# Reordering the next batch's attention around w_out, and one matmul for the two parts of v, in a fused attention and gated-MLP kernel

## The chip, the core and the metric

The kernel runs on one core of one Trainium2 chip. The metric is the device time of one execution in microseconds (us); less is better. A core has five engines that run their own programs and meet at semaphores: TensorE (PE: matmuls and transposes, into PSUM), VectorE (DVE), ScalarE (ACT), GpSimd (POOL) and SyncE (SP), which here issues DMAs. PSUM has 8 banks of 128 partitions x 512 f32 numbers. Every engine works through its program in order, so an instruction that waits holds all that stand behind it.

## The reference, cut to what matters

Three blocks follow one another, for 8 batches of 576 tokens. The attention is linear: no score matrix is made, k and v give a 64x64 matrix kv per head.

```
q_s = softmax(q over the 64 numbers of a head)          # 8 batches, 8 heads, 576 tokens, 64
k_s = softmax(k over the 576 tokens)
kv  = einsum('bhsd,bhse->bhde', k_s, v)
x   = einsum('bhsd,bhde->bhse', q_s, kv)                # heads side by side: 576 x 512
h = gelu(x @ w_in); u, v = halves(h)                    # 576 x 512 each
gated = u * (w_sg @ layernorm(v) + b_sg)
x = x + gated @ w_out
u = x + (V.T @ U.T applied over the tokens)             # rank 32
out = u + relu(u @ w_ch1) @ w_ch2                       # 512 -> 2048 -> 512
```

## The kernel before, in words

**Numbers in two parts.** Every f32 operand is split: its hi part is the number rounded to fp32r, written by ScalarE (functions that end in _h or _hi_), and its lo part is the rest, number - hi, written by GpSimd or VectorE (_l or _lo_). A product of two such operands is three matmuls: hi x hi, hi x lo and lo x hi.

**Stages.** Some 64 us load and split weights and make batch 0's x. Then a loop over the 8 batches runs to some 600 us. Pass b computes batch b's u half of w_in, gating, w_out and the rank-32 mixing, and between these pieces prepares batch n = b + 1: its k, q, kv and x, and its v half of w_in. The last pass prepares nothing. The rest, up to 1436 us, is the last block (w_ch1 and w_ch2) and is not touched.

**Heads in pairs.** Each batch has four pairs p = 0 to 3 of heads, 128 columns wide. Tokens lie on partitions, in TT = 5 tiles of 128 (the fifth holds 64 tokens; for q, k and v it is loaded twice, once per half of the partitions). The buffers of k, q and v hold two pairs: pair 2 comes into the place of pair 0, pair 3 into that of pair 1. So SP (load_pairs, L499) loads k and v of pair 2 once kv of pair 0 is done, and q of pair 2 once qT of pair 0 is done. A load of k or q is four DMA issues; one of v is three, since v_full is laid out by head.

**What is done with a pair** (the names stand in the order of the code, with their lines):
- k: k_max (L1819, VectorE: the maximum over the five tiles), kmax_T (L640, TensorE: transposes that of two pairs), k_colmax (L1824, VectorE), kmax_B (L651, TensorE: spreads the maximum over the partitions, PSUM bank 6), k_sub (L1828, VectorE), k_exp (L1165, ScalarE: exp twice, to k_hi and k_full), k_lo_ (L1611, GpSimd).
- v: v_hi_ (L1170, ScalarE), v_lo_ (L1607, GpSimd), v_4 (L1174, ScalarE: puts the fifth tile's lo into the lower half of its hi).
- kv (L658, TensorE): 14 matmuls over the five tiles. v_hi carries two columns of ones, so that the sum of k comes out in column 128. kv_inv (L1838, VectorE: 1 over that sum), kv_h (L1179, ScalarE: kv_hi = psum x kinv, two pieces of 64x64), kv_l (L1846, VectorE: kv_lo = psum x kinv - kv_hi, two pieces of 64x64).
- q: q_max (L1859, VectorE), q_sub (L1615, GpSimd), q_exp (L1188, ScalarE), q_sum (L1863, VectorE: a sum and two small steps), q_mul (L1621, GpSimd), qT (L683, TensorE: five transposes), qT_h (L1192, ScalarE), qT_l (L1874, VectorE).
- x (L692, TensorE: x^T of pair m from kv and qT, six matmuls), x_h (L1197, ScalarE), x_l (L1879, VectorE).

**What batch b does around it.** gating(b, m) (L758) makes four slabs of the token mixing; gate (L1937, VectorE) scales them and multiplies them with u, in g_full; g_h (L1225, ScalarE) and g_l (L1637, GpSimd, slabs 0 to 2) or g_l3 (L1946, VectorE, slab 3) split it. y_t(b, m) (L782, TensorE) adds x and gated @ w_out; its matmuls are those of three (L731), which moves 288 columns at a time. y_t(b, 0) takes the slabs kk = 0 to 3 in turn and waits for each slab's split. y_t_out (L1237, ScalarE) copies the result to us; y (L811) transposes it for the mixing, y_h (L1229, ScalarE) and y_l (L1950, VectorE) split that, t1 (L820) and mix (L832) use it. kv of pair p waits for kv_l of an earlier pair (its PSUM place), y(b, 0) for y_t_out(b, 3), qT(n, 3) for y_l(b, 1), x(n, 0) for qT_l(n, 2), x(n, 1) for qT_l(n, 3), x(n, 2) also for kv_l(n, 3), and x(n, 3) for x_l(n, 0).

**The order** is written out by hand, once per engine, in the functions batch of TensorE (L1007), ScalarE (L1409), GpSimd (L1743) and VectorE (L2083). TensorE's, from the gating on:

```
gating 0, gating 1, kv(n,0), gating 2, kv(n,1), gating 3, qT(n,0), y_t 0, kmax_T(n,1), y_t 1,
qT(n,1), kmax_B(n,1), y_t 2, y_t 3, kv(n,2), y 0, y 1, qT(n,2), y 2, kv(n,3), qT(n,3), y 3, y 4,
x(n,0) to x(n,3), t1, then the v half of n with the mixing of b between
```

Of the kernel before, what the change touches and what calls it, by code (L numbers as in the profile page):

```python
# [152 lines left out]
def fused_block(nc, q, k, v, w_in, g_ln, w_sg, b_sg, w_out, U, V, w_ch1, w_ch2, scratch, out):  # L153
    ctx = ExitStack()
    with ctx:
# [97 lines left out]
        v_full0, _ = place("v_full0", [P, 2, 2, TT, DH], F32, y_at + 2 * ring_bytes)  # L253
        v_lo0, _ = place("v_lo0", [P, 2, 2, TT, DH], F32R, y_at + 2 * ring_bytes)
        q_full0, _ = place("q_full0", [P, 2, TT, P], F32, y_at + 3 * ring_bytes)
        v_hi0, _ = place("v_hi0", [P, 2, TT, P + 2], F32R, y_at + 4 * ring_bytes)
        assert y_at + 4 * ring_bytes + 4 * 2 * TT * (P + 2) <= small_at and end4 == at[0]
# [1993 lines left out]
```

## Time and profile before

| what | value |
|---|---|
| median of 3 runs | 1439.6 us (1439.22 to 1439.81) |
| the profiled execution's own time | 1437.76 us |
| its span, first to last instruction | 1435.9 us |
| granted TensorE clock, mean | 0.997 of full speed |
| TensorE busy | 1389.5 us, 97% of the span |
| VectorE busy | 929.4 us, 65% |
| GpSimd busy | 698.7 us, 49% |
| ScalarE busy | 676.7 us, 47% |
| DMA, mean over the span | 75 GB/s |

The times of the runs are device times; the span lies inside the profiled execution's own time. Matmuls overlap in the pipeline of TensorE, so the durations of single matmuls add up to more than the time they take; the distance from the start of one to the start of the next is the pitch at which they go. A time on a row is counted from the span's start. In a timeline, equal instructions that follow one another are merged, with their count behind x; a bracket at the end of a row tells how long the engine was idle before it and what ended that. Names there are buffers: psum is any PSUM bank, and copies that go through one helper share its line (L1163 for ScalarE, L1602 for GpSimd, L1872 for VectorE).

### The profile page before, as it was taken

To read this page: it belongs to the slowest core of one execution; us is meant where nothing else is said; L and a number is where in the kernel's file an instruction comes from. 1 tells how busy PE (TensorE), PEld (TensorE's weight loads), DVE (VectorE), ACT (ScalarE), POOL (GpSimd) and SP (SyncE) were. 2 spreads that over 40 slices of the span, in tenths; PEclk is the share of its full clock that TensorE was granted. 3 is DMA by queue.
4 is the path that set the end of the run, shared out by engine and by line. 5 is a ranking of instruction groups with operands and counts; after the bars stand their busy time and mean duration, and the time that the engine had idled before them with its cause. 6 is when DMAs were issued, how large, how long until landed. Compare 5 with 4: busy or idle time off the path is not lost.

```text
span 1435.9 us, 20744 instructions
## 1 busy us (share of the span) xinstructions
PE 1389.5 (97%) x7673; PEld 1216.5 (85%) x7673; DVE 929.4 (65%) x1463; ACT 676.7 (47%) x1124; POOL 698.7 (49%) x504
## 2 busy tenths in 40 slices
PE   5999999999999999998999999999999999999997
PEld 4898989899898989897888888888888888888886
DVE  6776868686877769573345555845666555755554
ACT  5755555565555555543344333543354333543332
POOL 6674736364463647342374445633555345634320
PEclk9999999999999999999999999999999999999999
DMA  8323131313223231031431322142111411112111
GB/s 218 95 56 89 47 90 35 79 37 80 62 55 88 54 89 46 29 102 48 156 107 44 134 60 59 45 145 75 55 34 59 176 35 53 60 45 102 60 44 59
DMA packets 177470, 107.87 MB, mean 75 GB/s; under 512 B 105280, under 2 KB 154560, under 8 KB 176384
## 3 DMA queue, kind: packets, MB, share of 16 engines
q1 hardware_dynamic: 173376, 106.05, 25.5%
q10 hardware_dynamic: 4032, 0.98, 0.3%
q8 instruction: 40, 0.66, 0.2%
q14 instruction: 22, 0.18, 0.0%
HBM read 88.12 MB, written 18.87 MB: 75 GB/s over the span
## 4 chain that ended last, share of the span: by engine, by line
PE 67%; DVE 17%; POOL 7%; ACT 4%; issue 3%; ACTq 1%; DMA 0%; DVEq 0%; SPq 0%; POOLq 0%
PE psum L980 9%; PE psum L982 9%; PE psum L981 9%; PE psum L914 7%; PE psum L917 7%; PE psum L916 7%; PE psum L738 5%; POOL us L1644 2%; DVE g_full L1944 2%; DVE kmx L1821 2%; POOL q_full L1617 1%; DVE tmp_u L1940 1%; DVE tmp_u L1928 1%; DVE vn_full L1921 1%; PE psum L726 1%
## 5 line engine op out<-in xcount | busy, mean ns | idle before, releaser
L1602 POOL TENSOR_TENSOR w_lo<-w_full,w_hi 128x768 fp32r<-128x768 f32 (+1 forms) x72 | 177.5, 2468 | 159.9 <-ACT w_hi L1163 159.1
L2081 DVE TENSOR_TENSOR r_buf<-psum,r_buf 128x512 f32<-128x512 f32 x260 | 178.8, 689 | 79.8 <-PE psum L982 72.8
L980 PE MATMUL psum<-hid_hi,w_hi 128*128 128x512 f32 x576 | 225.4, 391 | 0.2 <-DVE hid_lo L2053 0.2
L982 PE MATMUL psum<-hid_hi,w_lo 128*128 128x512 f32 x576 | 224.3, 389 | 0.0
L981 PE MATMUL psum<-hid_lo,w_hi 128*128 128x512 f32 x576 | 224.1, 389 | 0.0
L1163 ACT ACTIVATE hid_full<-psum 128x512 f32<-128x512 f32 x128 | 76.6, 598 | 232.2 <-PE psum L917 232.2
L914 PE MATMUL psum<-ub_hi,w_hi 128*128 128x512 f32 x448 | 176.2, 393 | 0.0
L917 PE MATMUL psum<-ub_hi,w_lo 128*128 128x512 f32 x448 | 174.5, 390 | 0.0
L916 PE MATMUL psum<-ub_lo,w_hi 128*128 128x512 f32 x448 | 174.4, 389 | 0.0
L1390 ACT ACTIVATE hid_hi<-hid_full 128x512 fp32r<-128x512 f32 x128 | 79.5, 630 | 145.4 <-DVE hid_full L2071 118.3
L2053 DVE SCALAR_TENSOR_TENSOR hid_lo<-hid_full,hid_hi 128x512 fp32r<-128x512 f32 x128 | 92.0, 720 | 58.2 <-ACT hid_hi L1390 58.1
L982 PEld LDWEIGHTS psum<-hid_hi,w_lo 128*128 128x128 f32 x576 | 108.1, 188 | 22.8
L980 PEld LDWEIGHTS psum<-hid_hi,w_hi 128*128 128x128 f32 x576 | 108.1, 188 | 22.6 <-issue 0.6
L981 PEld LDWEIGHTS psum<-hid_lo,w_hi 128*128 128x128 f32 x576 | 108.2, 188 | 22.2
L1690 POOL TENSOR_TENSOR w_full<-w_a,w_full 128x256 f32<-128x256 f32 x32 | 26.0, 812 | 191.9 <-DMA w_a<-in_moe_w_ch 191.9
L1163 ACT ACTIVATE w_hi<-w_full 128x1024 fp32r<-128x1024 f32 (+1 forms) x112 | 107.3, 990 | 0.1
L1644 POOL TENSOR_TENSOR us<-tmp_u,us 128x576 f32<-128x576 f32 x32 | 45.3, 1435 | 127.2 <-ACT tmp_u L1163 127.2
L914 PEld LDWEIGHTS psum<-ub_hi,w_hi 128*128 128x128 f32 x448 | 84.1, 188 | 18.1 <-DVE hid_full L2065 1.3
L917 PEld LDWEIGHTS psum<-ub_hi,w_lo 128*128 128x128 f32 x448 | 84.1, 188 | 17.7
L916 PEld LDWEIGHTS psum<-ub_lo,w_hi 128*128 128x128 f32 x448 | 84.2, 188 | 16.9
L1872 DVE TENSOR_TENSOR w_lo<-w_full,w_hi 128x1024 fp32r<-128x1024 f32 x40 | 63.6, 1591 | 8.5 <-ACT w_hi L1163 8.5
L1602 POOL TENSOR_TENSOR v_lo<-v_full,v_hi 128x640 fp32r<-128x640 f32 x32 | 53.4, 1671 | 30.7 <-ACT v_hi L1163 30.7
(172 smaller groups left out, 3389.6 us busy)
## 6 DMA issues: line engine op xcount, KB each, us to landing
w_full<-in_moe_w_ch SPq DMA_DIRECT2D x40, 512.0 KB, 3.7
w_full<-in_moe_w_ch SPq DMA_DIRECT2D x40, 256.0 KB, 2.7
v_full<-in_v SPq DMA_DIRECT2D x32, 256.0 KB, 2.8
u_scratch<-us SPq DMA_DIRECT2D x32, 256.0 KB, 2.1
r_buf<-u_scratch SPq DMA_DIRECT2D x16, 512.0 KB, 8.6
out_dram<-obuf SPq DMA_DIRECT2D x8, 1024.0 KB, 6.6
k_full<-in_k SPq DMA_DIRECT2D x62, 128.0 KB, 2.7
q_full<-in_q SPq DMA_DIRECT2D x60, 128.0 KB, 2.7
```

What stands on the lines that cost most here:

```text
L914: mm(o, w1_hi[:, s, a, c], ub_hi[:, bo, kk], start=(start and kk == 0), stop=False, skip_group_check=True)
L916: mm(o, w1_hi[:, s, a, c], ub_lo[:, bo, kk], start=False, stop=False, skip_group_check=True)
L917: r = mm(o, w1_lo[:, s, a, c], ub_hi[:, bo, kk], start=False, stop=(kk == 1), skip_group_check=True)
L980: mm(o, w2_hi[:, s, r, wc], hid_hi[:, s, r, ch], start=(fresh and r == 0), stop=False)
L981: mm(o, w2_hi[:, s, r, wc], hid_lo[:, s, r, ch], start=False, stop=False)
L982: last = mm(o, w2_lo[:, s, r, wc], hid_hi[:, s, r, ch], start=False, stop=(full and r == 1))
L1163: return nc.scalar.activation(o, i, ACT.Copy)
L1390: nc.scalar.activation(hid_hi[:, g % 2, t // 2, t % 2], hid_full[:, g % 2, t // 2, t % 2], ACT.Relu).then_inc(hh_ready.sem, 1)
L1602: return nc.gpsimd.tensor_tensor(o, a, hi.bitcast(F32), ALU.subtract)
L1644: nc.gpsimd.tensor_tensor(us[:, m], tmp_u[:, m % 2], us[:, m], ALU.add).then_inc(us_ready.sem, 1)
L2053: ve.scalar_tensor_tensor(out=hid_lo[:, s, r, ch], in0=hid_full[:, s, r, ch], scalar=0.0, in1=hid_hi[:, s, r, ch].bitcast(F32), op0=ALU.ma ...
L2081: ve.tensor_tensor(r[:, n, ch, :], psum[:, n, :], r[:, n, ch, :], ALU.add).then_inc(e_ready.sem, 1)
```

## The change

**One matmul for the two parts of v.** v's two parts now lie side by side in one buffer v_both (two parts, five tiles, 130 columns), v_full in the place of the second. For the tiles 0 to 3, k_hi streams both parts in one matmul of 260 columns, the hi part to columns 0 to 129 of the PSUM bank and the lo part to columns 130 to 259; so these four tiles take two matmuls instead of three, and kv takes 10 instead of 14. kv_hi is rounded from the first half alone. VectorE's kv_l makes kv_w = first half x kinv - kv_hi (one operation of 128x128), waits for it, and adds the second half x kinv (two pieces of 64x64, as before). A load of v is four DMA issues, as one of k.

**New order.** kmax_T(n, 1) moves into y_t(b, 1), behind its first slab; x(n, 0) moves ahead of y(b, 3). On VectorE, k_max(n, 2) moves ahead of gate(b, 2), kv_l of pairs 0 and 1 behind the next gate, k_max(n, 3) behind g_l3, q_max(n, 2) ahead of the k_subs, qT_l(n, 1) behind them, kv_l(n, 2) ahead of y_l(b, 0), and kv_l(n, 3) ahead of qT_l(n, 3). On ScalarE, q_exp(n, 2) moves ahead of the k_exps, kv_h(n, 2) ahead of y_h(b, 0), kv_h(n, 3) ahead of qT_h(n, 3), and x_h(n, 0) ahead of y_h(b, 3). On GpSimd, k_lo_(n, 2) and q_mul(n, 2) move ahead of q_sub(n, 3).

```diff
-        v_full, o = place("v_full", [P, 2, 2, TT, DH])
-        v_lo, _ = place("v_lo", [P, 2, 2, TT, DH], F32R, o)
-        v_hi, _ = place("v_hi", [P, 2, TT, P + 2], F32R)
+        v_full, o = place("v_full", [P, 2, 2, TT, P + 2])
+        v_both, _ = place("v_both", [P, 2, 2, TT, P + 2], F32R, o)
+        kv_w, _ = place("kv_w", [P, P])
...
+        def kvp_both(b, p):
+            return psum[:, kv_bank(b, p), 0:2 * (P + 2)].rearrange("p (a n) -> p a n", a=2)
...
         def load_v(queue, b, p):
-            queue.dma_start(d[:, :, 0:4], v[b, 2 * p:2 * p + 2, 0:SM, :].rearrange("h (p j) d -> p h j d", j=4)
-                              ).then_inc(landed, 16)
+            load_full(queue, d, v, landed, b, p)
             load_rest(queue, d, v, landed, b, p, 2)
...
                 for j in range(TT):
-                    mm(o, kh[:, j], vh[:, j], start=(j == 0), stop=False, skip_group_check=True)
                     if j < 4:
-                        mm(o[:, 0:P], kh[:, j], vl[:, :, j, :], start=False, stop=False, skip_group_check=True)
+                        mm(kvp_both(b, p), kh[:, j], vb[:, :, j, :], start=(j == 0), stop=False,
+                           skip_group_check=True)
+                    else:
+                        mm(o, kh[:, j], vh[:, j], start=False, stop=False, skip_group_check=True)
                     last = mm(o, kl[:, j], vh[:, j], start=False, stop=(j == 4), skip_group_check=True)
...
# TensorE, batch
                 y_t(b, 0)
-                if not last:
-                    kmax_T(n, 1)
-                y_t(b, 1)
+                y_t(b, 1, None if last else lambda: kmax_T(n, 1))
...
                     qT(n, 3, (yl_ready.sem, yl_ready.done(b, 1)))
+                    x(n, 0)
                 for i in range(3, TT):
                     y(b, i)
...
# ScalarE, batch
                     qT_h(n, 1)
+                    q_exp(n, 2)
                     k_exp(n, 2)
                     k_exp(n, 3)
...
-                    q_exp(n, 2)
                     q_exp(n, 3)
                 y_t_out(b, 3, first)
+                if not last:
+                    kv_h(n, 2)
                 y_h(b, 0)
-                if not last:
-                    kv_h(n, 2)
...
+                    kv_h(n, 3)
                     qT_h(n, 3)
-                    kv_h(n, 3)
+                    x_h(n, 0)
...
# GpSimd, batch
                     q_sub(n, 2)
+                    k_lo_(n, 2)
+                    q_mul(n, 2)
                     q_sub(n, 3)
-                    k_lo_(n, 2)
                     k_lo_(n, 3)
-                    q_mul(n, 2)
...
# VectorE
             def kv_l(b, p):
-                o = kvp(b, p)
+                o = kvp_both(b, p)
                 dve.wait_ge(kvh_ready.sem, kvh_ready.done(b, p))
+                ve.scalar_tensor_tensor(out=kv_w[:, :], in0=o[:, 0, 0:P], scalar=kinv[:, p:p + 1],
+                                        in1=kv_hi[:, p].bitcast(F32), op0=ALU.mult, op1=ALU.subtract
+                                        ).then_inc(kvw_ready.sem, 1)
+                dve.wait_ge(kvw_ready.sem, kvw_ready.done(b, p))
                 for h in range(2):
                     r = slice(h * DH, (h + 1) * DH)
-                    last = ve.scalar_tensor_tensor(out=kv_lo[r, p, r], in0=o[r, r], scalar=kinv[r, p:p + 1],
-                                                   in1=kv_hi[r, p, r].bitcast(F32), op0=ALU.mult, op1=ALU.subtract)
+                    last = ve.scalar_tensor_tensor(out=kv_lo[r, p, r], in0=o[r, 1, r], scalar=kinv[r, p:p + 1],
+                                                   in1=kv_w[r, r], op0=ALU.mult, op1=ALU.add)
...
# VectorE, batch
                     kv_inv(n, 0)
+                    k_max(n, 2)
+                gate(b, 2)
+                if not last:
                     kv_l(n, 0)
-                gate(b, 2)
-                if not last:
                     kv_inv(n, 1)
-                    kv_l(n, 1)
-                    k_max(n, 2)
...
                 gate(b, 3)
                 if not last:
-                    k_max(n, 3)
+                    kv_l(n, 1)
                 g_l3(b)
...
+                    k_max(n, 3)
                     qT_l(n, 0)
                     k_colmax(n, 1)
-                    qT_l(n, 1)
+                    q_max(n, 2)
...
                     k_sub(n, 2)
                     k_sub(n, 3)
-                    q_max(n, 2)
+                    qT_l(n, 1)
+                    q_sum(n, 2)
                     q_max(n, 3)
-                    q_sum(n, 2)
                     q_sum(n, 3)
                     kv_inv(n, 2)
+                    kv_l(n, 2)
                 y_l(b, 0)
-                if not last:
-                    kv_l(n, 2)
                 y_l(b, 1)
...
                     kv_inv(n, 3)
+                    kv_l(n, 3)
                     qT_l(n, 3)
-                    kv_l(n, 3)
                     x_l(n, 0)
```

## Rows read from the trace of the kernel before

**Rows 1.** Window table, one pass: length, busy time of PE, PEld, DVE, ACT, POOL, clock, DMA share.

```profile
283.88:362.83 78.95, 77.04 (x530) 72.21 (x530) 60.07 (x108) 43.92 (x81) 40.89 (x32) 1.00 0.25 64
```

**Rows 2.** Timeline of TensorE in that pass: start, length, instruction. First and last of kv(n,0).

```profile
319.77 0.25 PE L677 MATMUL psum<-v_hi,k_hi 128*128 128x130 f32 x1
...
321.20 0.28 PE L680 MATMUL psum<-v_hi,k_lo 128*128 128x130 f32 x1
```

**Rows 3.** The same timeline: y_t(b,0), kv(n,2), kv(n,3), x(n,1) and x(n,3).

```profile
333.29 0.43 PE L738 MATMUL psum<-g_lo,wout_hi 128*128 128x288 f32 x2
333.56 0.42 PE L738 MATMUL psum<-g_hi,wout_lo 128*128 128x288 f32 x2
334.72 0.53 PE L738 MATMUL psum<-g_hi,wout_hi 128*128 128x288 f32 x2 [0.73 <-ACT g_hi L1163]
...
335.85 0.53 PE L804 MATMUL psum<-g_lo,wout_hi 128*128 128x288 f32 x2 [0.33 <-DVE g_lo L1872]
...
348.32 0.43 PE L738 MATMUL psum<-g_hi,wout_lo 128*128 128x288 f32 x2
348.93 0.33 PE L677 MATMUL psum<-v_hi,k_hi 128*128 128x130 f32 x1 [0.18 <-POOL k_lo L1602]
...
353.07 0.33 PE L677 MATMUL psum<-v_hi,k_hi 128*128 128x130 f32 x1 [0.21 <-DVE kv_lo L1852]
...
357.20 0.56 PE L713 MATMUL psum<-qT_hi,kv_hi 128*128 128x320 f32 x2
...
359.59 0.53 PE L713 MATMUL psum<-qT_hi,kv_hi 128*128 128x320 f32 x2 [0.37 <-DVE xT_lo L1872]
```

**Rows 4.** Timeline of VectorE, same pass: kv_inv(n,0), gate(b,2), k_max(n,2), g_l3(b).

```profile
324.54 0.16 DVE L1844 RECIPROCAL kinv<-ksum 128x1 f32<-128x1 f32 x1
...
326.33 0.82 DVE L1940 SCALAR_TENSOR_TENSOR tmp_u<-psum,gh,bias_h 128x576 f32<-128x576 f32 x1
327.18 1.77 DVE L1944 TENSOR_TENSOR g_full<-g_full,tmp_u 128x576 f32<-128x576 f32 x1
...
330.97 1.34 DVE L1821 TENSOR_REDUCE kmx<-k_full 128x128 f32<-128x640 f32 x1
...
335.04 0.75 DVE L1872 TENSOR_TENSOR g_lo<-g_full,g_hi 128x576 fp32r<-128x576 f32 x1
```

**Rows 5.** Timeline of GpSimd, same pass: g_l(b,0) and g_l(b,1); k_lo_(n,2) and k_lo_(n,3).

```profile
325.52 2.81 POOL L1602 TENSOR_TENSOR g_lo<-g_full,g_hi 128x576 fp32r<-128x576 f32 x2
...
347.30 3.09 POOL L1602 TENSOR_TENSOR k_lo<-k_full,k_hi 128x640 fp32r<-128x640 f32 x2
```

**Rows 6.** Groups by line and shape, VectorE, same pass: busy us, mean ns | idle before.

```profile
L1872 DVE TENSOR_TENSOR qT_lo<-psum,qT_hi 128x128 fp32r<-128x128 f32 x4 | 1.1, 282 | 0.0
```

**Rows 7.** Timeline of VectorE, end of the pass: y_l(b,0), kv_l(n,2), kv_inv(n,3), qT_l(n,3), kv_l(n,3).

```profile
351.84 0.69 DVE L1872 TENSOR_TENSOR y_lo<-psum,y_hi 128x512 fp32r<-128x512 f32 x1 [0.74 <-ACT y_hi L1163]
352.44 0.57 DVE L1852 SCALAR_TENSOR_TENSOR kv_lo<-psum,kinv,kv_hi 64x64 fp32r<-64x64 f32 x2
...
355.05 0.15 DVE L1842 TENSOR_SCALAR ksum<-psum 128x1 f32<-128x1 f32 x1
...
356.25 0.89 DVE L1872 TENSOR_TENSOR qT_lo<-psum,qT_hi 128x512 fp32r<-128x512 f32 x2 [0.86 <-ACT qT_hi L1163]
357.06 0.57 DVE L1852 SCALAR_TENSOR_TENSOR kv_lo<-psum,kinv,kv_hi 64x64 fp32r<-64x64 f32 x2
```

**Rows 8.** Timeline of the DMA issues on SP, same pass: first two of k(n,2).

```profile
321.64 1.34 SPq L471 DMA_DIRECT2D k_full<-in_k  x2
```

**Rows 9.** View of the tile k_full, 319 to 346 us: from issue to landing.

```profile
DMA to landing us min/median/max: 2.1/2.5/2.7
```

**Rows 10.** Timeline of ScalarE, same pass: kv_h(n,3).

```profile
356.25 0.63 ACT L1185 ACTIVATE kv_hi<-psum,kinv 64x64 fp32r<-64x64 f32 x2
```

**Rows 11.** Timeline of TensorE, first pass: y_t(0,0), and the start of kv(1,2).

```profile
95.86 0.53 PE L738 MATMUL psum<-g_hi,wout_hi 128*128 128x288 f32 x2 [0.83 <-POOL g_lo L1602]
...
111.71 0.30 PE L677 MATMUL psum<-v_hi,k_hi 128*128 128x130 f32 x1 [1.62 <-issue]
```

More of the change, by code:

```diff
@@ L252, in fused_block @@
         k_hi0, _ = place("k_hi0", [P, 2, TT, P], F32R, y_at + ring_bytes)
[L253 to L257, printed above, removed]
+        q_full0, _ = place("q_full0", [P, 2, TT, P], F32, y_at + 2 * ring_bytes)
+        v_full0, _ = place("v_full0", [P, 2, 2, TT, P + 2], F32, y_at + 3 * ring_bytes)
+        v_both0, _ = place("v_both0", [P, 2, 2, TT, P + 2], F32R, y_at + 3 * ring_bytes)
+        assert y_at + 3 * ring_bytes + 4 * 2 * 2 * TT * (P + 2) <= small_at and end4 == at[0]
         end_a = at[0]
@@ L291, in vfull, with vboth, vhi @@
         def vfull(b, p):
-            return (v_full0 if is_early(b, p) else v_full)[:, p % 2]
+            return (v_full0 if is_early(b, p) else v_full)[:, p % 2, 1, :, 0:P]
+        def vboth(b, p):
+            return (v_both0 if is_early(b, p) else v_both)[:, p % 2]
+        def vhi(b, p):
+            return vboth(b, p)[:, 0]
         def vlo(b, p):
-            return (v_lo0 if is_early(b, p) else v_lo)[:, p % 2]
-        def vhi(b, p):
-            return (v_hi0 if is_early(b, p) else v_hi)[:, p % 2]
+            return vboth(b, p)[:, 1, :, 0:P]
         def qfull(b, p):
@@ L319, in fused_block, with kv_bank @@
         kmaxB = psum[:, 6, 2 * P:4 * P].rearrange("p (s n) -> p s n", s=2)
+        def kv_bank(b, p):
+            return 6 if p == (2 if is_first(b) else 1) else 7
         def kvp(b, p):
-            bank = 6 if p == (2 if is_first(b) else 1) else 7
-            return psum[:, bank, (p % 2) * 256:(p % 2) * 256 + P + 2]
+            return psum[:, kv_bank(b, p), 0:P + 2]
+        def kvp_both(b, p):
+            return psum[:, kv_bank(b, p), 0:2 * (P + 2)].rearrange("p (a n) -> p a n", a=2)
         def halves(t):
@@ L372, in fused_block @@
         kinv_ready = event("kinv_ready", 4)
+        kvw_ready = event("kvw_ready", 4)
         kvh_ready = event("kvh_ready", 4)
@@ L780, in gating, with y_t @@
                 last.then_inc(gate_done.sem, 1)
-            def y_t(b, m):
+            def y_t(b, m, inner=None):
                 if m == 0:
@@ L796, in y_t @@
                 for kk in range(KT):
+                    if kk == 1 and inner is not None:
+                        inner()
                     if m == 0 and kk < 3:
@@ L1052, in batch @@
                 if not last:
-                    for m in range(KT):
+                    for m in range(1, KT):
                         x(n, m, (yl_ready.sem, yl_ready.done(b, 2)) if m == 2 else None)
@@ L1487, in batch @@
                 if not last:
-                    for m in range(KT):
+                    for m in range(1, KT):
                         x_h(n, m)
@@ L2114, in batch @@
                     kv_inv(n, 0)
-                    kv_l(n, 0)
+                    k_max(n, 2)
                 gate(b, 2)
                 if not last:
+                    kv_l(n, 0)
                     kv_inv(n, 1)
-                    kv_l(n, 1)
-                    k_max(n, 2)
                 else:
@@ L2152, in batch @@
                     kv_inv(n, 3)
+                    kv_l(n, 3)
                     qT_l(n, 3)
-                    kv_l(n, 3)
                     x_l(n, 0)
                 y_l(b, 3)
+                y_l(b, 4)
                 if not last:
                     x_l(n, 1)
-                y_l(b, 4)
-                if not last:
                     x_l(n, 2)
```

23 lines of the change are left out of this document (12 added, 11 removed).

## The prediction

> **What bounds the kernel now.** I read the page first, then the window table, then the timelines of one pass of the batch loop, engine by engine. The pass from 283.88 to 362.83 us lasts 78.95 us, and TensorE is busy in 77.04 of them at the full granted clock, the upper of its two levels (2.4 GHz) [rows 1]. So a microsecond goes only by giving TensorE less to do or by removing one of its few waits. Seven of the eight batches prepare the next one and hold the changed code; the stage from 600 us on does not, and I leave it alone.
>
> Where TensorE has work it issues at a steady pitch: the 14 matmuls of one kv run from 319.77 to 321.20, that is 1.43 / 13 = 0.110 us each (ten of them 130 columns wide, four 128) [rows 2]; two matmuls of 288 columns take 333.56 - 333.29 = 0.27, so 0.133 each [rows 3]. Against this pitch the waits of the pass can be read as lost time. In y_t(0) the group due at 333.83 starts at 334.72 (g_h(3) of ScalarE), lost 0.89; four matmuls later, at 335.25, the next is due and starts at 335.85 (g_l3 of VectorE), lost 0.60. kv(n,2) is due at 348.59 and starts at 348.93, lost 0.34. kv(n,3) loses 0.21 and x(n,3) 0.37 by the trace's own idle figure [rows 3]. Together 2.4 us a pass.
>
> Why y_t(0) waits is seen on VectorE: gate(2) runs from 326.33 to 328.95, its product alone taking 1.77 [rows 4], because GpSimd's two g_l run from 325.52 to 328.33 [rows 5] and the product ends only 0.62 after them. Then come kv_inv(1), kv_l(1), 1.34 of k_max(2) from 330.97 on, gate(3), k_max(3), and g_l3 only at 335.04 [rows 4].
>
> **Part 1, the fused matmul.** Of 14 matmuls, 8 become 4 of 260 columns. Their pitch is not in the trace: below by 0.110 (130 columns), above by 0.133 (288). It is nearest to 288; 28 columns fewer at 2.4 GHz are 0.012, so 0.121. A kv then takes 4 x 0.121 + 6 x 0.110 = 1.14 instead of 1.54: 0.40 saved, 1.6 a pass; the ends give 1.4 and 1.8. TensorE being the bound, this is on the path where nothing else ends later.
> The Trainium skill's page "TensorE: Matmul & The Clock Gate", section "Back-to-back issue gap", puts an isolated matmul at N/2.4 + 2.5 ns, an estimate of 0.111 us for 260 columns, which would make this term 1.8; it gives 0.1225 for 288 columns, where the trace has 0.133, so I keep the rows' value.
>
> **Part 2, VectorE's third step in kv_l.** New is one 128x128 operation from PSUM and a wait for itself. Nearest row: the 128x128 subtraction from PSUM, 282 ns [rows 6]; with the wait 0.33. Bounds: 0.28, and 0.69 for one of 128x512 [rows 7]. kv_l takes 0.60 to the next instruction today (0.57 and 0.03 [rows 7]) and so goes to 0.93, four times a pass. The add takes the place of a subtract of equal size, at nothing.
>
> **Part 3, the gating stretch.** Up to kv_inv(0), which ends at 324.70 [rows 4], VectorE does what it did. Now k_max(2) follows at once. Its k load is issued on SP when kv(n,0) ends: at 321.64 before, at 321.25 now. Two issues take 1.34, so the fourth starts 2.0 after the first; k lands 2.1 to 2.7, mostly 2.5 after its issue [rows 8, 9]. So k(2) is there at 325.75 (at most 325.95), k_max(2) ends at 327.1, and gate(2)'s product still ends at 328.95, since GpSimd holds it: the 1.34 is free, as long as VectorE's part of gate(2) ahead of the product (0.85) is done by 328.3: 0.35 to spare. Then kv_l(0) 0.93 and kv_inv(1) 0.35 to 330.2; TensorE, 0.8 earlier by its two kv's, is done with gating(3) by then, so gate(3) starts at 330.2 and ends at 331.8 (its product behind GpSimd's g_l(2)); g_h(3) on ScalarE to 332.5; beside it kv_l(1) to 332.75; g_l3 (0.75 [rows 4]) to 333.65, with 0.15 for v_lo(2) on GpSimd. TensorE needs g_h(3) at 333.83 - 0.8 = 333.0 and g_l3 at 333.6. Of the 1.49 lost, 0.1 stays; bounds 0 and 1.1 (k(2) 1 us later).
> Next late is kmax_T(n,1), now inside y_t(1): k_max(3) comes after g_l3 and ends at 334.95, and TensorE asks at 335.4. Cover of 0.45; if it is gone, each further microsecond is TensorE's.
>
> **Part 4, k and q of the second pairs.** The v loads are four issues instead of three, so what is behind them on SP, v(2), k(3), v(3) and q(2), moves back by 0.67 per v load [rows 8], 1.3 for q(2), which lands at 337.2. q_max(2) waits for it, with k_sub(2) and k_sub(3) queued behind; but those need kmax_B, which TensorE issues after y_t(1), at 338.6. No cost. From there ScalarE does k_exp(2) to 341.6, and k_lo(2) (1.55 on GpSimd [rows 5]), now ahead of q_sub(3), is ready at 343.3; kv(n,2) is due at 346.6: its 0.34 goes. The price: q_sub(3) stands behind k_lo(2) and q_mul(2), so q_exp(3) ends at 346.85 and y_t_out(3), queued behind it on ScalarE, at 347.5. TensorE's y(0) needs that at 347.7: 0.2 to spare, the thinnest cover of the change.
>
> **Part 5, the tail.** Here VectorE decides. kv_h(2) is ready at about 349.1. Then, by the pitches of [rows 7]: kv_l(2) 0.93, y_l(0) 0.60, then y_l(1), qT_l(2) and y_l(2) 2.0, kv_inv(3) 0.35, ScalarE's kv_h(3) 0.70 (0.63 [rows 10] and the way there and back), kv_l(3) 0.93, qT_l(3) 0.81, together 6.3 to 355.45. TensorE can start kv(n,3) at 350.1, 0.5 late (0.2 before), does qT(3), x(0) and y(3), y(4) by 353.95, and needs qT_l(3) for x(1): a new wait of 1.5. Before, x(1) started at 357.20 [rows 3], almost without one, since qT_l(3) went ahead of kv_l(3). In exchange x(3) finds x_l(0) done: 0.4 back. So in the tail the 0.8 of kv(2) and kv(3) is given back.
>
> **Sum.** Per pass: kv 1.6, y_t(0) 1.4, kv(2) 0.34, x(3) 0.4, minus 0.3 at kv(3), minus 1.5 at x(1), plus 0.2 of small waits at qT(2): 2.1, 12.8 in six passes. In the first pass y_t(0) waits for GpSimd (0.83 at 95.86), so the first two kv's gain nothing; the 1.62 before kv(n,2) goes [rows 11]: 1.6. Ahead of the loop TensorE mostly waits and the kv's gain little; four more issues put the weights' loads 2.7 us back [rows 8] and kv_l is longer. Bounds: 1.6 gained (four kv's), 2.7 lost; I take 0.5 lost, near the middle, as both act on parts of one chain. In all 13.9. The profiled execution took 1437.76 (span 1435.9), 1.84 under the median of 1439.6, so 1437.76 becomes 1423.9, and the median **1425.7**. From no change a measurement can tell about 0.2%, 2.9 us.
>
> **The rivals.** (a) The tail does not bind: should kv_h(2) and the loads of VectorE come 1.5 earlier, the pass gains 3.6, in all 23 us: 1416. For it: waits of 0.2 to 0.4 are all that TensorE has in the tail today [rows 3]. Against it: VectorE goes from 351.84 to 355.05 without a gap there today [rows 7], and the change gives it more. (b) VectorE is held at k_max(2), now ahead of gate(2): if k(2) lands 1 us later than I have it, gate(2), gate(3), g_l3 and k_max(3) all move, y_t(0) keeps 1.1 of its wait, a pass gains 1.1: 1432; at 2 us later there is no difference left. Against it: k lands at most 2.7 after its issue in this stretch [rows 9]. (c) The slower side: GpSimd's new order holds y_t_out(3). Place: q_exp(3) ahead of it on ScalarE, fed by q_sum(2), q_mul(2), q_sub(3) in a row. Beyond its cover of 0.2 every microsecond is TensorE's; from 2.3 us late the kernel is slower than before, and at 3.3, two more GpSimd operations, by 1.0 in six passes: 1446. For it: VectorE's small q_sum steps are held while GpSimd runs, and here they meet k_lo(2). Against it: that hold is in my times once. (d) The change does not do what it says: a moving operand of two pieces runs at 0.22. Then the kv term is gone and the waits' gain of 0.5 a pass is left: 1436. Against it: today's v_lo operand is in two pieces too and keeps 0.110.
>
> **How the numbers follow.** Chances: forecast 0.52, (a) 0.18, (b) 0.16, (c) 0.09, (d) 0.05. Faster by over 0.2%: all of the forecast and (a), most of (b), half of (d): 0.84. Within: 0.07, the far end of (b) and (d). Slower: 0.09. The range takes the forecast with 0.9 to 3.6 us a pass and most of (a) and (b), leaving out (c) and the far ends: 1415 to 1434.
>
> **What would show it.** Right: the 260-column matmuls 0.12 apart; g_hi and g_lo gone from TensorE's waits in y_t(0); no wait for k_lo before kv(n,2); a new wait of 1 to 2 us for qT_lo before x(n,1); passes of about 76.8 us. Wrong: TensorE waiting for kmx inside y_t(1), for us before y(0), or VectorE waiting for k_full ahead of gate(2) for more than 1 us.

## The result, and the profile after

| | before | after |
|---|---|---|
| median of 4 runs each, us | 1439.41 (1437.71 to 1439.81) | 1428.22 (1426.15 to 1430.03) |
| ratio, with 95% interval | | 0.9924 (0.9907 to 0.9941) |
| the profiled execution / its span, us | 1437.76 / 1435.9 | 1429.15 / 1426.4 |
| granted TensorE clock, mean | 0.997 | 0.994 |

The change saves 11.2 us; 13.9 were forecast. The span can be cut at two places that both traces have: the first kmax_T inside the loop (batch 1, pairs 0 and 1), and the first matmul of t1 in each pass.

| stretch | before, us | after, us | difference |
|---|---|---|---|
| start to the first kmax_T of the loop | 63.26 | 65.25 | +2.0 |
| from there to t1 of pass 0 | 60.03 | 60.32 | +0.3 |
| t1 of pass 0 to t1 of pass 6 (a pass) | 474.49 (79.08) | 461.55 (76.92) | -12.9 |
| t1 of pass 6 to the end | 838.1 | 839.3 | +1.2 |

So the passes gave what was forecast, and each of the three other stretches got longer. First the passes. The window table of one pass, t1 to t1 (columns as in [rows 1]):

```profile
279.59:356.53 76.94, 74.95 (x517) 70.83 (x516) 61.22 (x113) 43.94 (x82) 40.53 (x32) 1.00 0.27 67
```

Cut in the same way (281.42 to 360.54), this pass took 79.12 us before, with TensorE busy in 77.21 and VectorE in 60.08. So VectorE does 1.1 us more and TensorE 2.3 less, in a pass that is 2.2 us shorter: TensorE still does nothing but work, apart from some 2 us of waits. The timeline of TensorE shows which (a number in brackets is idle time and what ended it): kv(n,0), slab 3 of y_t(b,0), kmax_T, the last matmul of kv(n,2) with y(b,0), kv(n,3) and x(n,1).

```profile
317.91 0.36 PE L687 MATMUL psum<-v_both,k_hi 128*128 128x260 f32 x1
...
318.17 0.33 PE L687 MATMUL psum<-v_both,k_hi 128*128 128x260 f32 x1
...
318.40 0.33 PE L687 MATMUL psum<-v_both,k_hi 128*128 128x260 f32 x1
...
318.98 0.28 PE L691 MATMUL psum<-v_both,k_lo 128*128 128x130 f32 x1
...
331.21 0.43 PE L749 MATMUL psum<-g_hi,wout_hi 128*128 128x288 f32 x2
331.48 0.43 PE L749 MATMUL psum<-g_hi,wout_lo 128*128 128x288 f32 x2
331.74 0.43 PE L817 MATMUL psum<-g_lo,wout_hi 128*128 128x288 f32 x2
...
333.34 0.38 PE L657 MATMUL psum<-ident,kmx 128*128 128x128 f32 x2
...
345.38 0.27 PE L691 MATMUL psum<-v_both,k_lo 128*128 128x130 f32 x1
345.64 1.06 PE L830 MATMUL psum<-ident,us 128*128 128x128 f32 x8
...
348.21 0.39 PE L687 MATMUL psum<-v_both,k_hi 128*128 128x260 f32 x1 [0.52 <-DVE kv_lo L1869]
...
353.78 0.56 PE L724 MATMUL psum<-qT_hi,kv_hi 128*128 128x320 f32 x2 [1.44 <-DVE qT_lo L1889]
```

A pair of 260 and 130 columns takes 0.23 us (318.40 - 318.17). Slab 3 of y_t(b,0) waits no longer, where [rows 3] lost 0.89 and 0.60. The waits ahead of kv(n,2) and x(n,3) are gone too. What is left is 0.52 before kv(n,3) and a new 1.44 before x(n,1); and y(b,0) starts 0.15 late, since kv(n,2) is through at 345.49, 0.11 behind the start of its last matmul. The timeline of VectorE in the same pass: kv_inv(n,0), k_max(n,2) and gate(b,2), kv_l(n,1), g_l3, k_max(n,3); then the tail.

```profile
322.46 0.16 DVE L1857 RECIPROCAL kinv<-ksum 128x1 f32<-128x1 f32 x1
323.92 1.34 DVE L1834 TENSOR_REDUCE kmx<-k_full 128x128 f32<-128x640 f32 x1 [1.29 <-DMA k_full<-in_k]
325.16 0.82 DVE L1957 SCALAR_TENSOR_TENSOR tmp_u<-psum,gh,bias_h 128x576 f32<-128x576 f32 x1
326.01 0.85 DVE L1961 TENSOR_TENSOR g_full<-g_full,tmp_u 128x576 f32<-128x576 f32 x1
...
329.63 0.34 DVE L1863 SCALAR_TENSOR_TENSOR kv_w<-psum,kinv,kv_hi 128x128 f32<-128x128 f32 x1
330.00 0.58 DVE L1869 SCALAR_TENSOR_TENSOR kv_lo<-psum,kinv,kv_w 64x64 fp32r<-64x64 f32 x2
330.61 0.98 DVE L1889 TENSOR_TENSOR g_lo<-g_full,g_hi 128x576 fp32r<-128x576 f32 x1
331.51 1.30 DVE L1834 TENSOR_REDUCE kmx<-k_full 128x128 f32<-128x640 f32 x1
...
350.97 0.17 DVE L1857 RECIPROCAL kinv<-ksum 128x1 f32<-128x1 f32 x1
351.84 0.35 DVE L1863 SCALAR_TENSOR_TENSOR kv_w<-psum,kinv,kv_hi 128x128 f32<-128x128 f32 x1 [0.70 <-ACT kv_hi L1197]
352.23 0.58 DVE L1869 SCALAR_TENSOR_TENSOR kv_lo<-psum,kinv,kv_w 64x64 fp32r<-64x64 f32 x2
352.84 0.89 DVE L1889 TENSOR_TENSOR qT_lo<-psum,qT_hi 128x512 fp32r<-128x512 f32 x2
```

Against [rows 4]: VectorE stands 1.29 for k(2), then makes k_max(2), and only then comes to gate(2)'s product, which now takes 0.85 instead of 1.77, as GpSimd's two g_l are nearly over by then (they run from 323.44 to 326.25). From the end of kv_inv(0) to the end of that product it is 4.24 us (322.62 to 326.86), and before it was 4.25. So the wait and k_max(2) fill the time in which VectorE before waited 1.01 for ScalarE's kv_hi(0), made kv_lo(0) and was held in the product. It also waited 1.15 for kv_hi(1) ahead of gate(3). Now kv_l of either pair stands behind a gate, and both waits for kv_hi are gone. VectorE before, kv_l(n,0) and kv_l(n,1):

```profile
325.71 0.58 DVE L1852 SCALAR_TENSOR_TENSOR kv_lo<-psum,kinv,kv_hi 64x64 fp32r<-64x64 f32 x2 [1.01 <-ACT kv_hi L1185]
...
330.36 0.58 DVE L1852 SCALAR_TENSOR_TENSOR kv_lo<-psum,kinv,kv_hi 64x64 fp32r<-64x64 f32 x2 [1.15 <-ACT kv_hi L1185]
```

In the tail VectorE stands idle for 0.70 between kinv and kv_w, until kv_hi(3) has come from ScalarE, and qT_lo(3), which TensorE asks for at 352.34 (353.78 - 1.44), starts only at 352.84.

Now the three other stretches. Ahead of the loop, VectorE's q_sum(0,3), and with it GpSimd: the kernel after, VectorE first.

```profile
33.58 2.38 DVE L1884 TENSOR_SCALAR qsume<-qsum 128x10 f32<-128x10 f32 x1
```

```profile
32.04 1.56 POOL L1615 TENSOR_TENSOR k_lo<-k_full,k_hi 128x640 fp32r<-128x640 f32 x1
33.56 2.36 POOL L1615 TENSOR_TENSOR win_lo<-win_full,win_hi 128x1024 fp32r<-128x1024 f32 x1
36.29 1.26 POOL L1636 TENSOR_TENSOR q_full<-q_full,qinv 128x640 f32<-128x640 f32 x1 [0.36 <-DVE qinv L1886]
```

A step on ten numbers per partition takes 2.38 us: it starts 0.02 behind win_lo and ends with it. Before the change it took 0.67, begun at 33.47, when win_lo started at 34.08. TensorE then waits 2.10 for q_full(3). But up to there nothing is lost against the kernel before: qT(0,3), behind that wait, starts at 37.69, and before the change at 37.81. The loss comes next. x(0,2), which waits for VectorE's xT_lo, starts at 39.36 instead of 38.93; and the same work from there on (x(0,2), x(0,3), the first twelve matmuls of 512 columns with w_in and five transposes) takes 7.76 us instead of 6.17, at a granted clock of 0.69 instead of 1.00. From its end to the first u half of the loop it is 14.9 us in both. Window table of that work, the kernel after and then the one before:

```profile
39.36:47.12 7.76, 7.76 (x30) 6.66 (x30) 3.28 (x7) 4.51 (x6) 1.76 (x2) 0.69 1.00 235
```

```profile
38.93:45.10 6.17, 5.72 (x29) 4.74 (x30) 2.94 (x6) 4.51 (x6) 1.78 (x2) 1.00 1.01 200
```

In the first pass, TensorE waits twice for GpSimd's g_lo, and behind the second wait its matmuls of 288 columns go at 0.24 (two in 0.48) instead of 0.133, from about 98.9 to 102.2; the granted clock in the window 98 to 103 is 0.66. Timeline of TensorE, and that window:

```profile
96.22 0.53 PE L749 MATMUL psum<-g_hi,wout_hi 128*128 128x288 f32 x2 [0.84 <-POOL g_lo L1615]
...
98.11 0.54 PE L749 MATMUL psum<-g_hi,wout_hi 128*128 128x288 f32 x2 [0.83 <-POOL g_lo L1615]
...
99.15 0.68 PE L749 MATMUL psum<-g_hi,wout_hi 128*128 128x288 f32 x2
99.63 0.68 PE L749 MATMUL psum<-g_hi,wout_lo 128*128 128x288 f32 x2
```

```profile
98.00:103.00 5.00, 4.89 (x25) 4.89 (x26) 2.37 (x4) 1.65 (x3) 2.71 (x3) 0.66 0.07 16
```

### The profile page after: what moved, and what is told of

Its sections match the earlier page's. It is cut to its first block, busy times and chain, and to the rows that moved or that the text cites. A ratio compares the mean times of both kernels' runs of the same rounds, so it can differ in the third digit from the quotient of the medians.

```text
span 1426.4 us, 20578 instructions
## 1 busy us (share of the span) xinstructions
PE 1376.7 (97%) x7545; PEld 1207.4 (85%) x7545; DVE 940.8 (66%) x1497; ACT 678.1 (48%) x1124; POOL 695.8 (49%) x504
## 4 chain that ended last, share of the span: by engine, by line
PE 84%; DVE 7%; POOL 4%; ACT 2%; issue 1%; SPq 1%; ACTq 1%; DMA 0%; DVEq 0%
PE psum L749 16%; PE psum L993 9%; PE psum L995 9%; PE psum L994 9%; PE psum L927 7%; PE psum L930 7%; PE psum L929 7%; PE psum L737 3%; PE psum L739 3%; PE psum L738 3%; PE psum L724 2%; DVE qT_lo L1889 1%; POOL q_full L1630 1%; PE psum L918 1%; PE psum L919 1%
## 5 line engine op out<-in xcount | busy, mean ns | idle before, releaser
L2078 DVE TENSOR_TENSOR hid_full<-psum,hid_full 128x512 f32<-128x512 f32 x32 | 22.1, 692 | 66.6 <-ACT hid_full L1175 66.6
```

## The experiments

All ran beside the kernel before, in three groups (e1 to e4, e5 to e8, e9 and e10), each kernel 4 to 11 times; a ratio is to the kernel before in the same group, whose medians were 1439.16, 1438.43 and 1439.61 us. The table cuts the one trace of each kernel as above; "a pass" is a sixth of the way from t1 of pass 0 to that of pass 6, "end" the rest of the span.

| kernel | median, us | ratio to before (95%) | first kmax_T | from there to t1 | a pass | end |
|---|---|---|---|---|---|---|
| e1 fused alone | 1439.77 | 1.0005 (0.9996 to 1.0014) | 64.78 | 59.35 | 79.08 | 839.5 |
| e2 order alone | 1429.07 | 0.9934 (0.9923 to 0.9946) | 63.24 | 58.64 | 77.67 | 839.6 |
| e3 after, old tail | 1414.80 | 0.9833 (0.9820 to 0.9846) | 64.83 | 58.67 | 75.34 | 839.5 |
| e4 after, w_out early | 1426.07 | 0.9910 (0.9897 to 0.9922) | 64.58 | 57.90 | 77.04 | 839.6 |
| e5 order, old tail | 1421.08 | 0.9878 (0.9863 to 0.9893) | 64.23 | 57.38 | 76.59 | 838.1 |
| e6 after, old gating | 1440.46 | 1.0015 (1.0006 to 1.0024) | 65.61 | 58.31 | 79.32 | 838.0 |
| e7 after, q_mul early | 1426.10 | 0.9914 (0.9900 to 0.9927) | 64.03 | 58.76 | 77.02 | 839.4 |
| e8 e3, e4 and e7 | 1412.10 | 0.9816 (0.9803 to 0.9830) | 64.13 | 56.37 | 75.28 | 838.0 |
| e9 after, old GpSimd | 1429.85 | 0.9919 (0.9904 to 0.9934) | 66.28 | 59.18 | 77.17 | 839.5 |
| e10 e8, kv_inv early | 1411.69 | 0.9810 (0.9796 to 0.9823) | 62.99 | 56.26 | 75.19 | 838.0 |

### e1 and e2: each part alone

e1 keeps the fused matmul, v_both and the new kv_l, in the old order; e2 keeps the new order with the old kv.

> The kernel before with the fused matmul alone (v_both, four v issues, the third step in kv_l), every order as before. Before is 1439.4 us, after 1428.2. Theory A (mine): a kv gets 0.44 us shorter, but in the old order each of those savings runs into a wait that VectorE or GpSimd ends: kv(n,0) and kv(n,1) into g_h(3) and g_l3 in y_t(b,0) (those waits grow by about 0.9 a pass in sum, and by up to 0.3 more for the longer kv_l), kv(n,2) into kv_lo before kv(n,3) and k_lo. So the gain is between -0.5 and 0.5 us a pass: 1436 to 1443 us. Rival B: the shorter kv lies on the path whatever the order; then 1.76 us a pass in seven passes, 1427 us, and the new order is worth nothing. Also told apart here: if the 1.8 us that the stage ahead of the loop loses in the kernel after comes from the v loads and kv_l, the first u_half starts near 62.0 us here as well; if it comes from the new order, near 60.2.

> The kernel before with the new order of all four engines alone: 14 matmuls a kv, v_hi and v_lo apart, kv_l without its third step. Theory A: the waits for g_hi, g_lo, k_lo and xT_lo go as in the kernel after (2.4 us a pass with the others), a wait for qT_lo before x(n,1) comes, but shorter than 1.4 us, since kv_l(2) and kv_l(3) are 0.33 shorter each and TensorE reaches x(n,1) 0.4 later: 0.5 to 0.9. Net gain 1.2 to 1.6 us a pass, 7 to 10 in six: 1429 to 1432 us, so most of the change's gain comes from the order and the fused matmul adds 1 to 4 us on top. Rival B: the two parts simply add; the order gives about 0.5 us a pass (the prediction's sum without its kv term): 1436 us. Ahead of the loop: the first u_half near 60.2 us if the v loads and kv_l cause the loss there.

Alone, the fused matmul gives nothing that the runs can tell, and the pass of its trace stays at 79.08. (One of its six passes takes 80.48, at a granted clock of 0.98; the other five take 78.80.) The list of TensorE's waits in e1 (total, times, longest) says where its saving went:

```profile
PE psum L749 <- ACT g_hi L1174: 11.0, 7, 1.7
PE psum L699 <- POOL q_full L1634: 6.5, 11, 1.1
```

Before the change the first wait came to 5.2 us, seven times. One of the seven is in the last pass, with 1.2 in both kernels; so the 5.8 more are 0.96 a pass, the two kv's ahead of y_t(b,0) and the longer kv_l. The second was 3.0, four times, none of them in the loop; in e1 seven are, of 0.46 us each. There the saving of the two later kv's goes, and not into kv_lo and k_lo as theory A had it. The order alone gives 10.1 us; its wait before x(n,1) is 1.22, where 0.5 to 0.9 was expected. In what the two parts gain, theory A holds for both, and B (each part worth its own sum) falls. The first u half starts at 60.03 in e2 and 61.03 in e5, the two kernels without the fused part (before 60.05), and at 61.3 to 63.1 in the six kernels with it that leave q_mul(0,3) where it was (after 62.05): most of the loss ahead of the loop comes with the fused part.

### e3 and e5: the tail

```diff
# ScalarE, batch
-                    kv_h(n, 3)
                     qT_h(n, 3)
+                    kv_h(n, 3)
# VectorE, batch
-                    kv_l(n, 3)
                     qT_l(n, 3)
+                    kv_l(n, 3)
```

> The kernel after with one move undone: qT_h(n,3) ahead of kv_h(n,3) on ScalarE and qT_l(n,3) ahead of kv_l(n,3) on VectorE, as before the change. Theory A: the 1.44 us for which TensorE waits ahead of x(n,1) in each pass come from this order, since qT_lo(3) stands behind kv_l(3); with it undone x(n,1) waits 0 to 0.4, and x(n,2), which needs kv_lo(3), 0 to 0.4. Gain 0.8 to 1.3 us a pass, 6 to 9 in seven: 1419 to 1422 us. Rival C: VectorE has that much work in the tail whatever its order (kv_l is 0.33 longer four times), so that the wait only moves to x(n,2), for kv_lo(3): gain 0 to 0.3 a pass, 1426 to 1428 us.

> The new order alone (14 matmuls a kv, as in e2_order_only), with qT_h(n,3) and qT_l(n,3) ahead of kv_h(n,3) and kv_l(n,3) as in e3_tail_swap. It completes the square: before 1439.2, order 1429.1, order and fused 1428.2, order, fused and this move 1414.8. Theory A: with the move the tail stops binding, so that the order without the fused matmul leaves a pass of about 76.7 us (79.08 less the 2.4 of waits), 1.3 below e2_order_only's 77.98: 1421 us, 1419 to 1423; the fused matmul is then worth 6 to 8 us, where with the new order's own tail it is worth 1. Rival C: the two parts add up, each with its own share whatever the tail; 24.4 less 12.3 for the kv's (1.76 a pass, seven passes): 1427 us.

(The 77.98 in the second is a misreading; the rows of t1 give 77.67.) e3 gains 13.4 us over the kernel after, more than the 6 to 9 expected (11.4 of the span: 9.5 in six passes, 1.7 in the first), and e5 8.0 over e2. x(n,1) and x(n,2) wait no more. Window table of one pass of e3, and VectorE in its tail:

```profile
350.04:425.40 75.36, 74.80 (x517) 70.94 (x516) 61.18 (x114) 43.94 (x82) 40.57 (x32) 1.00 0.28 68
```

```profile
346.15 0.17 DVE L1857 RECIPROCAL kinv<-ksum 128x1 f32<-128x1 f32 x1
346.31 0.89 DVE L1889 TENSOR_TENSOR qT_lo<-psum,qT_hi 128x512 fp32r<-128x512 f32 x2
347.12 0.34 DVE L1863 SCALAR_TENSOR_TENSOR kv_w<-psum,kinv,kv_hi 128x128 f32<-128x128 f32 x1
347.50 0.58 DVE L1869 SCALAR_TENSOR_TENSOR kv_lo<-psum,kinv,kv_w 64x64 fp32r<-64x64 f32 x2
```

qT_lo(3) now fills the time in which kv_hi(3) is made; kv_w follows without a gap, and is no later behind kinv than in the kernel after (0.97 against 0.87). VectorE does the same work in both (61.22 and 61.18 us a pass), so its amount was not the limit: rival C falls. TensorE is idle for 0.56 of 75.36. With e1, e2 and e5 this closes a square: in the medians the fused matmul is worth nothing in the old order, 0.9 us in the new one (the intervals of the kernel after and e2 overlap) and 6.3 in the new one with the old tail (1421.08 - 1414.80). The loss ahead of the loop, which comes with it, is in these figures; by the pass it is worth 0, 0.75 and 1.25 us. It pays in full only where no wait stands behind it.

### e6: VectorE's order in the gating

```diff
                     kv_inv(n, 0)
-                    k_max(n, 2)
+                    kv_l(n, 0)
                 gate(b, 2)
                 if not last:
-                    kv_l(n, 0)
                     kv_inv(n, 1)
+                    kv_l(n, 1)
+                    k_max(n, 2)
...
                 gate(b, 3)
                 if not last:
-                    kv_l(n, 1)
+                    k_max(n, 3)
                 g_l3(b)
...
-                    k_max(n, 3)
```

> The kernel after with VectorE's order in the gating stretch alone as before the change: kv_l(n,0) ahead of gate(b,2), kv_l(n,1) and k_max(n,2) behind it, k_max(n,3) ahead of g_l3. Theory A: the waits for g_hi and g_lo in y_t(b,0) come back as in e1_fused_only (11.0 and 3.3 us over seven passes, 2.0 a pass) and nothing behind takes them up: 1.7 to 2.1 a pass, 1438 to 1441 us. Rival H: GpSimd, whose g_l holds gate's product, ends the gating whatever VectorE's order is, and the waits went through the other moves: 1428 to 1430 us.

With these four moves undone, all of the gain is lost (12.2 us over the kernel after), and both large waits stand side by side. Its list of waits:

```profile
PE psum L724 <- DVE qT_lo L1889: 11.1, 8, 1.4
PE psum L749 <- ACT g_hi L1175: 11.0, 7, 1.7
```

VectorE's waits for kv_hi ahead of the gates are back too, 1.01 and 1.14 in the pass from 281.97. One of e6's six passes takes 80.65, at a granted clock of 0.98; the other five take 79.05, 2.1 more than the 76.92 of the kernel after. Theory A holds: the gain in the gating hangs on these four moves together. Which of them counts most was not run apart.

### e4 and e7: the first pass, and ahead of the loop

e4 splits w_out ahead of the loop; e7 moves one GpSimd step there:

```diff
# e4: ScalarE, behind the first half of w_sg; GpSimd; both taken out of the first pass
+            wout_h()
...
                 wsg_l(j)
+                if j < 2:
+                    wout_l(2 * j)
+                    wout_l(2 * j + 1)
# e7: GpSimd, ahead of the loop
+            q_mul(0, 3)
             pool.wait_ge(s_hi["win_v"], 1)
             sub(win_lo[:, 0:2, G:2 * G], win_full[:, 0:2, G:2 * G], win_hi[:, 0:2, G:2 * G])
-            q_mul(0, 3)
```

> The kernel after with the split of w_out moved out of the first pass: wout_h to ScalarE's work ahead of the loop, behind the first half of w_sg; wout_l of GpSimd to the same stage, two slabs behind each half of w_sg_lo. Theory D: in the first pass TensorE waits twice 0.83 us for g_lo, which GpSimd makes only behind wout_lo (5.55 us), and afterwards runs 3.4 us at a granted clock of half, which costs 1.7 more; both go, and the pitch of the 288-column matmuls around 99 us is 0.133 instead of 0.24. Gain 2 to 4 us: 1424 to 1426 us. Rival E: the stage ahead of the loop is bound by ScalarE and GpSimd, so the 5.5 us that GpSimd gets there come back as a later first u_half (up to 5.5 us): 1428 to 1432 us.

> The kernel after with one GpSimd step moved ahead of the loop: q_mul(0,3) in front of the first half of win_lo instead of behind it. In the kernel after, VectorE's small step for qsum(0,3) starts at 33.58 us, 0.02 after GpSimd has begun win_lo (2.36 us), and takes 2.38; before the change it took 0.67, begun 0.61 ahead of win_lo. Theory I: this step, and not the v loads, is what makes the stage ahead of the loop 2.0 us longer (kmax_T(1,0) at 65.25 instead of 63.26): it holds kinv, kv_hi, qT_lo and q_full of pair 3, TensorE waits 2.10 for q_full and then runs at a lower granted clock. With the move the step takes under 0.7, kmax_T(1,0) comes at 62.5 to 63.5, the time is 1425.5 to 1427 us. Rival J: the four v issues, which put the loads of the weights later, set that stage's end: kmax_T(1,0) stays at 64.8 to 65.3, 1428 us.

e4 gains 2.1 us, at the edge of what D gave (its interval, 0.9897 to 0.9922, overlaps that of the kernel after). No wait for g_lo is left in its first pass and the granted clock stays at 1.00; its stretch to t1 is 2.4 shorter. But a part comes back: kmax_T, behind k_max(n,3), now waits 1.46 there. E is not seen: kmax_T comes no later than in e1 and e3.

e7 too gains 2.1 (its interval overlaps as well), and the held step shows the mechanism at once. Timelines of e7, VectorE and GpSimd:

```profile
34.01 0.17 DVE L1884 TENSOR_SCALAR qsume<-qsum 128x10 f32<-128x10 f32 x1
```

```profile
34.51 1.26 POOL L1636 TENSOR_TENSOR q_full<-q_full,qinv 128x640 f32<-128x640 f32 x1 [0.91 <-DVE qinv L1886]
```

0.17 us with GpSimd idle, against 2.38 beside win_lo. The Trainium skill's page "SBUF — State Buffer", section "Who interferes with whom", says that the two engines share a pair of ports, which the one that starts first keeps for its whole instruction; the trace agrees, as the step ends 0.04 us behind win_lo (33.58 + 2.38 against 33.56 + 2.36). In e4 and e6, where it starts 0.32 and 0.63 us behind win_lo, it ends 0.03 behind it too. kmax_T comes 1.2 us earlier than in the kernel after, 0.8 later than before; I had expected 62.5 to 63.5. x(0,2) now starts at 38.80, earlier than before the change, though TensorE waits 1.82 for xT_lo there. What is left of the loss is the clock: the work from x(0,2) on takes 7.10 us in e7, at a granted clock of 0.76. e8 has e7's move too, and so has e10, with the same work ahead of the loop as e8; e8 is at the lower clock there (kmax_T at 64.13), e10 at the full one:

```profile
38.36:44.75 6.39, 5.72 (x29) 4.72 (x29) 3.29 (x7) 4.52 (x6) 2.70 (x2) 1.00 1.15 302
```

kmax_T of e10 comes at 62.99, no later than before the change, with the four v issues in place: rival J falls. So I holds for the held step, and the rest of the 2.0 is time at the lower clock. These are single traces; e2 and e5, with the same work ahead of the loop and the clock not lowered there, differ by 1.0.

### e8, e9 and e10: together, and two small ones

e9 puts GpSimd's order back (q_sub(n,3), k_lo_(n,2), k_lo_(n,3), q_mul(n,2)) in the kernel after. e10 has, in e8:

```diff
+                    kv_inv(n, 2)
                     q_sum(n, 3)
-                    kv_inv(n, 2)
                     kv_l(n, 2)
```

> The kernel after with the three moves of e3_tail_swap, e4_wout_early and e7_qmul_early together. If they lie in different stretches and add up: 1428.2 - 13.4 - 2.1 - 2 = 1410.7 us, 1409.5 to 1412. Rival K: w_out's split and win_lo stand one behind the other on GpSimd ahead of the loop, so that of the last two only one counts: 1412.5 to 1413.5 us.

> The kernel after with GpSimd's order alone as before: q_sub(n,3) and k_lo_(n,2), k_lo_(n,3) ahead of q_mul(n,2). Theory M (the prediction's): the new order saves TensorE 0.34 us a pass ahead of kv(n,2), no more; with the old one k_lo(2) ends near 267.3 in the pass where kv(n,2) is due at 267.6, so little or nothing is lost there, but q_mul(2), now behind k_lo(3), ends near 270, 0.5 to 0.8 after TensorE asks for qT(n,2) at 269.6. Lost 0.3 to 0.8 a pass: 1430 to 1434 us. Rival N: what GpSimd does here has slack in the new order, as y_t_out(3) comes earlier and everything else waits for VectorE: 1427 to 1429 us.

> The kernel of e8_all_fix with kv_inv(n,2) ahead of q_sum(n,3) on VectorE. The last wait that TensorE has in each pass there is 0.52 us ahead of kv(n,3), for kv_lo(2); kv_inv(2) starts at 262.65, behind the 1.2 us of q_sum(3), though kv(n,2) is done by about 262.1. Theory O: with the move kinv, kv_hi and kv_lo of pair 2 come 0.4 earlier and the wait shrinks to about 0.1; q_mul(3) comes 0.5 later but is asked for only by qT(n,3): gain 0.3 to 0.4 a pass, 1409.5 to 1410.5 us. Rival P: q_sum(3) behind kv_inv(2) makes q_full(3) late for qT(n,3), or ScalarE's y_t_out(3) holds kv_h(2) anyway: 1412 to 1413 us.

e8 is 26.3 us under the kernel before (1438.43 beside it), 16.1 under the kernel after, and lies between its two expectations: of the two small gains most, not all, remains. e9's time can't be told from that of the kernel after (its runs go from 1425.8 to 1430.2). Its rows show two new waits, 0.22 for k_lo(2) and 0.46 for q_mul(2), and the 0.52 before kv(n,3) gone; y_t_out(3) is done 0.6 to 1.1 us ahead of y(b,0); the pass is 0.25 longer, a little under M's 0.3. e10 does less than O gave: the last wait of its pass is

```profile
263.02 0.39 PE L687 MATMUL psum<-v_both,k_hi 128*128 128x260 f32 x1 [0.34 <-DVE kv_lo L1868]
```

0.34 instead of 0.52. The pass is 0.09 shorter, with no difference in time from e8 that the runs can tell. VectorE now waits for kv(n,2) until 260.57 with q_sum(3) behind it, whose data is there at 259.94; and kv_w comes only after the 1.2 us of q_sum(3), in place of a gap of 0.70.

## Why the prediction was right, and where it was not

**The fused matmul: right.** From its first matmul to 0.11 us behind the start of its last, kv takes 1.18, 1.12, 1.11 and 1.22 us in the pass; before 1.54, 1.51, 1.61 and 1.62: 1.65 saved, 1.6 forecast. A pair of 0.23, less 0.11 for its 130 columns, leaves 0.12 for 260 (0.121 forecast). The formula for an isolated matmul in the Trainium skill's page "TensorE: Matmul & The Clock Gate", section "Back-to-back issue gap", would make such a pair 0.168 (an estimate); the trace has 0.23, and the page itself says that the formula counts too little at small N.

**kv_l: right.** 0.98 from kv_w to the next instruction (329.63 to 330.61), 0.93 forecast.

**The gating: right, for a reason that is right in part.** 0.1 of the 1.49 was to stay; none does. Counted from the end of kv_inv(0), gate(2)'s product ends after 4.24 us (4.25 forecast) and g_l3 after 8.97 (8.95 forecast); TensorE asks for g_lo(3) after 9.12, where 8.9 was forecast. But "gate(2)'s product still ends at 328.95, since GpSimd holds it" gives the wrong reason: k_max(2) ends after 2.6 (2.4 forecast), and the product, begun later, is hardly held (0.85). And what the moves of kv_l gain, the waits of 1.01 and 1.15 for kv_hi, the text does not name. One thing on its list of what would show it wrong is there: VectorE waits for k_full ahead of gate(2) for more than 1 us (1.29 here, 1.20 to 2.01 in the seven passes). The sign was set too tight, since the sum itself has 1.05 (324.70 to 325.75); rival (b) is there by 0.2 us, not by 1. kmax_T has 0.53 behind k_max(3) (0.45 forecast).

**k and q of the second pairs: right before kv(n,2), but the thinnest cover did not hold.** No wait before kv(n,2). Before y(0) 0.2 was to spare, and nothing is: y_t_out(3) ends at 345.50, 0.01 behind the moment when kv(n,2) is through, and y(0) starts 0.14 behind it. In six of the seven passes y(0) is 0.0 to 0.15 late. In the other it is 0.50 late: there q(2) landed late (VectorE waits 2.07 for it), and the trace shows the wait for us that stands on the list of what would show the prediction wrong:

```profile
191.87 1.06 PE L830 MATMUL psum<-ident,us 128*128 128x128 f32 x8 [0.34 <-ACT us L1175]
```

So what rival (c) describes is there, but with about 1 us in seven passes it is far from the 2.3 us a pass from which it makes the kernel slower. With GpSimd's old order (e9) y(0) is not late.

**The tail: right in size, half right in cause.** 0.52 before kv(n,3) and 1.44 before x(n,1), where 0.5 and 1.5 were forecast. The text also has it that x(1) hardly waited before because qT_l(3) went ahead of kv_l(3). But "Here VectorE decides" takes VectorE's work and its order as given. The 0.70 of kv_h(3), in the sum as ScalarE's time, is a gap in VectorE's work, and the text does not ask what else could stand in it. e3 puts qT_l(3) there, and the price is gone: a pass gains 3.74, about what rival (a) gave for a tail that doesn't bind (3.6, 1416 us; e3 takes 1414.8). Its condition, kv_h(2) and VectorE's loads 1.5 us earlier, is not what did it.

**The sum of six passes: right.** 12.8 forecast, 12.9 measured.

**The first pass: wrong.** 1.6 gained was forecast, 0.3 lost measured. The step that failed is the term "the 1.62 before kv(n,2) goes [rows 11]: 1.6". The 1.62 went, but the tail's price was not charged in this pass, though the wait before x(1) is here too (1.43 at 122.83); behind the wait for g_lo, which the text left as it was, TensorE ran for 3.3 us at a lower clock (1.6 us, the difference to e7 in this stretch); and the waits for g_lo grew from 1.2 to 1.7 in all. Against that, the kv's do gain here: e1 is 0.7 shorter in this stretch than the kernel before.

**Ahead of the loop: wrong in size and cause.** 0.5 lost was forecast, between bounds of 1.6 gained and 2.7 lost; 2.0 was lost. The step that failed is "four more issues put the weights' loads 2.7 us back": from the first twelve matmuls with w_in to the first u half it is 14.9 us before and after, so no weight is late. In its place stand 0.4 us for VectorE's xT_lo, with a VectorE step that fell behind GpSimd's win_lo (e7), and 1.6 for the work behind it at the lower clock. Rival (c) knew that hold, but in the loop only.

**The end: 1.2 lost where nothing was changed.** This is the clock, below. In all 12.9 - 2.0 - 0.3 - 1.2 = 9.5 us of span. The two profiled executions differ by 8.6 in their own time; the medians differ by 11.2, since the profiled execution after is above its median and that of before under its own. So that 11.2 comes near 13.9 is in part luck: outside the passes 1.1 gained was forecast and 3.5 lost measured in the traces, and 1.7 of that comes back between these two executions and the medians.

## What to carry to other kernels

When an engine hands work to another and waits for the answer, something that is ready belongs into that gap; before giving up a gain as eaten by a busy engine, look in its timeline for the idle time in front of the late step. Filling such a gap with something longer than the gap gives little (e10). Time taken off the engine that bounds is worth nothing until the wait behind it is gone, so size each part with the others in place. And where VectorE has small steps, look at what GpSimd starts beside them: here 0.67 us became 2.38 when GpSimd's start moved by half a microsecond, and it is 0.17 with GpSimd idle.
